# Attention's 128x128 transposes replaced by 64x64 identity products, with one copy for three of them and a new order of all units

### What is the reference?

```python
B, H, S, D = 4, 8, 768, 40
for t in range(S):
    y[:, :, t] = np.einsum('bhd,bhde->bhe', rt, state)
    Sa = np.einsum('bhde,bhe->bhd', state, at)
    state_decay = state * wt[:, :, None, :] - np.einsum('bhd,bhe->bhde', Sa, bt)
    state = state_decay + np.einsum('bhd,bhe->bhde', vt, kt)
...
x = _moe_ref(x=attention_out, **moe_kwargs)
return _moe2_ref(x=x, **moe2_kwargs)
```

### What was edited?

The units tokb, tokk, xsd and ut become sixteen 64x64 products with an identity each (minus the identity for tokb, in place of the factor -1 of its copy). tokk, tokb and tokd write columns 0, 160 and 320 of one pair of banks, and one copy on ScalarE takes all three out. tok_of is laid out by pair, the DMA copies two thirds of it into tok, and y reads the last third. upd_b now stands ahead of upd_k. All four orders are new, and so are the banks and which semaphore covers the reuse of which bank.

```diff
-ORDER_DVE = [("du2", -3), ("m1", -2), ("xt", -4), ("u", -3), ("xs", -2), ("y", -4), ("m2", -2), ("n8", -2), ("suff", 0), ("aa", -1),
-             ("ak", -1), ("rv", -3), ("decay", 0), ("ru", -3)]
-ORDER_POOL = [("bt", -1), ("t_neg", -2), ("xs2", -2), ("at", -1), ("kt", 0), ("nt0", -1), ("mt0", -1)]
-ORDER_PE = [("abk", -1), ("sol0", -2), ("tokd", -1), ("tokb", -1), ("res1", -2), ("rv", -3), ("sol1", -2), ("ru", -3), ("nn0", -1),
-            ("res2", -2), ("y_s", -3), ("n2", -1), ("y_k", -3), ("sol2", -2), ("n2t", -1), ("y_b", -3), ("m1", -1), ("res3", -2),
-            ("n4", -1), ("upd_k", -3), ("upd_b", -3), ("n4t", -1), ("sol3", -2), ("xsd", -2), ("m2", -1), ("rhs_v", -1), ("n8", -1),
-            ("rhs_a", -1), ("ut", -2), ("tokk", 0), ("m3", -1)]
-ORDER_ACT = [("rhs", -1), ("m3", -1), ("ut", -2), ("du0", -1), ("tokd", 0), ("tokb", 0), ("res1", -1), ("tokk", 0), ("du1", -1),
-             ("nn0", 0), ("res2", -1), ("n2", 0), ("n2t", 0), ("res3", -1), ("n4", 0), ("n4t", 0), ("xsd", -1)]
+ORDER_DVE = [("xs", -2), ("m2", -2), ("n8", -2), ("suff", 0), ("aa", -1), ("ak", -1), ("decay", 0), ("rv", -3), ("ru", -3), ("du2", -2), ("m1", -1), ("xt", -3), ("u", -2), ("y", -3)]
+ORDER_POOL = [("bt", 0), ("xs2", -1), ("at", 0), ("nt0", 0), ("mt0", 0), ("kt", 1), ("t_neg", 0)]
+ORDER_PE = [("m3", -2), ("tokd", -1), ("sol0", -2), ("abk", -1), ("res1", -2), ("tokk", -1), ("tokb", -1), ("rv", -3), ("sol1", -2),
+            ("nn0", -1), ("ru", -3), ("res2", -2), ("y_s", -3), ("n2", -1), ("n2t", -1), ("sol2", -2), ("upd_b", -3), ("upd_k", -3),
+            ("m1", -1), ("res3", -2), ("n4", -1), ("y_k", -3), ("n4t", -1), ("sol3", -2), ("y_b", -3), ("xsd", -2), ("m2", -1),
+            ("rhs_v", -1), ("n8", -1), ("rhs_a", -1), ("ut", -2)]
+ORDER_ACT = [("n4t", -1), ("xsd", -2), ("rhs", -1), ("ut", -2), ("m3", -1), ("du0", -1), ("res1", -1), ("tok", 0), ("du1", -1),
+            ("nn0", 0), ("res2", -1), ("n2", 0), ("n2t", 0), ("res3", -1), ("n4", 0)]
...
-                if name == "tokb":
-                    nc.scalar.mul(tok_of[n % NTOK][:, 0, :, :], src, -1.0).then_inc(done["tokb"], 1)
-                else:
-                    nc.scalar.copy(tok_of[n % NTOK][:, 1, :, :], src).then_inc(done["tokk"], 1)
-            if name == "tokd":
...
-                nc.scalar.copy(by_pair(tokd[n % NTOK]), pair_heads("tokd")).then_inc(done["tokd"], 1)
+                nc.scalar.copy(tok_of[n % NTOK][:, :, :, :].rearrange("p q i c -> p q (i c)"), bank["tokb"][:, :, 0:3 * HA * D]).then_inc(ready["tok"], 1)
...
-            if name == "tokb":
-                take(n, "ut", -2)
-                for a in range(HA):
-                    last = nc.tensor.transpose(out[:, a * P:a * P + P], bt[:, 2 * a:2 * a + 2, :].rearrange("p q t -> p (q t)"), ident[:, :])
-                    took(n, a, last, ("ut", -2))
-                last.then_inc(filled["tokb"], 1)
+            if name in ("tokd", "tokb", "tokk"):
+                src = {"tokd": decay, "tokb": bt, "tokk": kt}[name]
+                if name == "tokd":
+                    take(n, "ut", -2)
+                for a, b, par in every:
+                    c = TOK_AT[name] + a * D
+                    q = tok_half(par ^ b if name == "tokd" else par)
+                    last = mm(out[q, b, c:c + D], src[dims(b), 2 * a + par, 0:C], (neg_eye if name == "tokb" else eye)[dims(b), 0:D])
+                    if name == "tokd":
+                        took(n, 4 * a + 2 * b + par, last, ("ut", -2))
+                last.then_inc(filled[name], 1)
...
             if name == "xsd":
-                take(n, "n4", 1)
-                for a in range(HA):
-                    last = nc.tensor.transpose(out[:, a * P:a * P + P], xs[:, 2 * a:2 * a + 2, :].rearrange("p q d -> p (q d)"), ident[:, :])
-                    took(n, a, last, ("n4", 1))
+                take(n, "xt", -1)
+                for a, b, par in every:
+                    last = mm(out[own(par), b, a * D:a * D + D], xs[dims(b), 2 * a + par, 0:D], eye[dims(b), 0:D])
+                    took(n, 4 * a + 2 * b + par, last, ("xt", -1))
                 last.then_inc(filled["xsd"], 1)
...
             if name == "ut":
                 if n == NG - 1:
                     pe.wait_ge(ready["u"], 1)
-                take(n, "m2", 1)
-                for a in range(HA):
-                    last = nc.tensor.transpose(out[:, a * P:a * P + P], u[:, 2 * a:2 * a + 2, :].rearrange("p b d -> p (b d)"), ident[:, :])
-                    took(n, a, last, ("m2", 1))
+                take(n, "xsd")
+                for a, b, par in every:
+                    q = tok_half(par)
+                    last = mm(out[own(b), par, a * C:a * C + C], u[q, 2 * a + b, 0:D], eye[q, :])
+                    took(n, 4 * a + 2 * b + par, last, "xsd")
                 last.then_inc(filled["ut"], 1)
```

More of the change, by code:

```diff
@@ L38 @@
-ORDER_ACT = [("rhs", -1), ("m3", -1), ("ut", -2), ("du0", -1), ("tokd", 0), ("tokb", 0), ("res1", -1), ("tokk", 0), ("du1", -1),
-             ("nn0", 0), ("res2", -1), ("n2", 0), ("n2t", 0), ("res3", -1), ("n4", 0), ("n4t", 0), ("xsd", -1)]
-BANKS = {"abk": (True, 0), "upd_k": (True, 1), "y_s": (True, 0), "ru": (True, 1), "rv": (True, 0), "tokd": (True, 1), "m3": (True, 1), "nn0": (False, 0), "n2": (False, 0), "n2t": (False, 1), "m1": (False, 0), "n4": (False, 1), "n4t": (False, 0), "m2": (False, 0), "n8": (False, 1), "xsd": (False, 1), "ut": (False, 0), "tokb": (False, 0), "tokk": (False, 1), "y_k": (True, 0), "y_b": (True, 0), "upd_b": (True, 1)}
+ORDER_DVE = [("xs", -2), ("m2", -2), ("n8", -2), ("suff", 0), ("aa", -1), ("ak", -1), ("decay", 0), ("rv", -3), ("ru", -3), ("du2", -2), ("m1", -1), ("xt", -3), ("u", -2), ("y", -3)]
@@ new lines @@
+ORDER_POOL = [("bt", 0), ("xs2", -1), ("at", 0), ("nt0", 0), ("mt0", 0), ("kt", 1), ("t_neg", 0)]
+ORDER_PE = [("m3", -2), ("tokd", -1), ("sol0", -2), ("abk", -1), ("res1", -2), ("tokk", -1), ("tokb", -1), ("rv", -3), ("sol1", -2),
[3 rows of a table added]
+ORDER_ACT = [("n4t", -1), ("xsd", -2), ("rhs", -1), ("ut", -2), ("m3", -1), ("du0", -1), ("res1", -1), ("tok", 0), ("du1", -1),
+            ("nn0", 0), ("res2", -1), ("n2", 0), ("n2t", 0), ("res3", -1), ("n4", 0)]
+BANKS = {"abk": (True, 0), "upd_k": (True, 1), "upd_b": (True, 1), "y_s": (True, 0), "ru": (True, 1), "rv": (True, 0), "tokd": (True, 1), "m3": (True, 0),
+         "nn0": (False, 1), "n2": (False, 0), "n2t": (False, 1), "m1": (False, 0), "n4": (False, 1), "n4t": (False, 0), "m2": (False, 1), "n8": (False, 0),
+         "xsd": (True, 1), "ut": (True, 1), "tokb": (True, 1), "tokk": (True, 1), "y_k": (True, 0), "y_b": (True, 0)}
@@ L42 @@
+TOK_AT = {"tokk": 0, "tokb": HA * D, "tokd": 2 * HA * D}
 PORT_AFTER = {"kt": ("suff", 0), "mt0": ("decay", 1), "xs2": ("y", -2)}
-EMPTY = {"m3": 1, "ut": 2, "du0": 1, "r": 2, "res1": 1, "du1": 1, "rv": 2, "cp": 2, "res2": 1, "ru": 2, "du2": 1, "vb": 2, "res3": 1, "u": 1, "xsd": 1}
+EMPTY = {"m3": 1, "n8": 1, "ut": 2, "du0": 1, "r": 2, "res1": 1, "du1": 1, "rv": 2, "cp": 2, "res2": 1, "ru": 2, "du2": 1, "vb": 2, "res3": 1, "u": 1, "xsd": 1, "xt": 2}
 WARM = 22
@@ L49 @@
           "sol3", "res1", "res2", "res3", "upd_k", "upd_b", "ut", "ru", "rv", "y_k", "y_b")
-DONE = ("at", "suff", "total", "decay", "aa", "tokb", "tokk", "tokd", "xs2", "xt", "y")
-READY = ("bt", "kt", "at", "ak", "nt0", "mt0", "t_neg", "nn0", "n2", "n2t", "n4", "n4t", "n8", "m1", "m2", "m3", "xs", "xsd", "rhs", "du0", "du1",
-         "du2", "res1", "res2", "res3", "u", "ut", "ru", "rv", "rhs_v", "va", "vb", "r", "cp")
+DONE = ("at", "suff", "total", "decay", "aa", "xs2", "xt", "y")
+READY = ("bt", "kt", "at", "ak", "nt0", "mt0", "t_neg", "nn0", "n2", "n2t", "n4", "n4t", "n8", "m1", "m3", "xs", "xsd", "rhs", "du0", "du1",
+         "du2", "res1", "res2", "res3", "u", "ut", "ru", "rv", "rhs_v", "va", "vb", "r", "cp", "tok", "xt")
 def attention(nc, ctx, blk, ins, consts, x_dram, following, early):
@@ L74, in attention @@
     kt = sb("kt", [P, H, C])
-    tok_of = [sb(f"tok_of{i}", [P, 2, H, D]) for i in range(NTOK)]
-    tok = sb("tok", [P, 2, H, D])
-    tokd = [sb(f"tokd{i}", [P, H, D]) for i in range(NTOK)]
+    tok_of = [sb(f"tok_of{i}", [P, 2, 3, HA * D]) for i in range(NTOK)]
+    tok = sb("tok", [P, 2, 2, HA, D])
     aa = [sb(f"aa{i}", [P, H, C]) for i in range(2)]
@@ L95, in attention @@
     xt = [sb(f"xt{i}", [P, H, D]) for i in range(2)]
-    ident = sb("ident_a", [P, P])
     masks = sb("masks", [P, 2, HA * C])
-    eye = sb("eye", [P, C])
+    eyes = sb("eye", [P, 2, C])
+    eye, neg_eye = eyes[:, 0, :], eyes[:, 1, :]
     block = sb("block", [P, C])
@@ L153, in pair_heads, with pair_tokens @@
     def pair_heads(name):
-        return bank[name][:, :, 0:HA * D].rearrange("p q (a d) -> p q a d", a=HA)
+        c = TOK_AT.get(name, 0)
+        return bank[name][:, :, c:c + HA * D].rearrange("p q (a d) -> p q a d", a=HA)
+    def pair_tokens(name):
+        return bank[name][:, :, 0:HA * C].rearrange("p q (a t) -> p q a t", a=HA)
     def in_r(i):
```

(102 more changed lines are left out.)

15 lines of the change are left out of this document (7 added, 8 removed).

### What does the profiler show before the change?

One profiled execution on the slowest core, in us unless ns is written; L12 is line 12 of the kernel. 1 busy time (PEld: TensorE's weight loads), 2 busy tenths in 40 slices (PEclk: granted clock), 3 DMA queues, 4 the chain that ended last, 5 costly groups with the idle time before them and its releaser, 6 DMA issues.

```text
span 967.3 us, 48214 instructions
## 1 busy us (share of the span) xinstructions
PE 929.4 (96%) x21324; PEld 892.2 (92%) x21324; DVE 496.7 (51%) x930; ACT 348.4 (36%) x756; POOL 300.9 (31%) x354
## 2 busy tenths in 40 slices
PE   6899999999999968999999999999999999999998
PEld 4798888898888868999999999999999999999998
DVE  4476767676767649763344433337733223322322
ACT  3466655566655624431222211132322112212210
POOL 6466565656565533964000000029400000000000
PEclk9999999999999989999999999999999999999999
DMA  5368566678666432223000000002000000000000
GB/s 167 112 187 280 189 193 200 205 217 269 205 215 202 144 107 72 83 63 101 1 0 0 0 0 0 0 0 83 14 1 22 21 0 27 14 20 14 7 20 20
DMA packets 47936, 84.01 MB, mean 87 GB/s; under 512 B 5936, under 2 KB 27440, under 8 KB 47888
## 3 DMA queue, kind: packets, MB, share of 16 engines
q1 hardware_dynamic: 46272, 79.28, 25.9%
q0 software_dynamic: 880, 3.69, 1.2%
q10 hardware_dynamic: 736, 0.48, 0.2%
HBM read 67.69 MB, written 7.86 MB: 78 GB/s over the span
## 4 chain that ended last, share of the span: by engine, by line
PE 87%; issue 3%; DVE 3%; POOL 2%; ACT 1%; SPq 1%; DMA 1%; DVEq 0%; POOLq 0%; ACTq 0%
PE d_bank L1490 14%; PE d_bank L1504 13%; PE pp L481 11%; PE c_bank L1504 11%; PE c_bank L1490 11%; PE pr L481 9%; PE ps L481 4%; POOL at L260 2%; PE t_bank L1639 2%; PE t_bank L1626 2%; PE f_bank L1218 2%; PE ps L677 1%; PE ps L537 1%; PE c_pre L1474 1%; PE d_pre L1474 1%
## 5 line engine op out<-in xcount | busy, mean ns | idle before, releaser
L1406 ACT ACTIVATE d_h_hi<-d_bank 128x384 fp32r<-128x384 f32 x96 | 47.1, 491 | 197.3 <-PE d_bank L1490 197.3
L1443 DVE SCALAR_TENSOR_TENSOR d_h_lo<-d_bank,d_h_hi 128x384 fp32r<-128x384 f32 x96 | 53.4, 557 | 72.1 <-ACT d_h_hi L1406 72.1
L1406 ACT ACTIVATE c_h_hi<-c_bank 128x384 fp32r<-128x384 f32 x80 | 37.4, 489 | 143.9 <-PE c_bank L1490 143.9
L1504 PE MATMUL d_bank<-w_lo,d_h_hi 128*128 128x320 f32 x288 | 89.0, 309 | 0.0
L1504 PE MATMUL d_bank<-w_hi,d_h_lo 128*128 128x320 f32 x288 | 89.0, 309 | 0.0
L1504 PE MATMUL d_bank<-w_hi,d_h_hi 128*128 128x320 f32 x288 | 89.0, 309 | 0.0
L1504 PE MATMUL c_bank<-w_hi,c_h_hi 128*128 128x320 f32 x240 | 74.8, 312 | 0.0
L1504 PE MATMUL c_bank<-w_hi,c_h_lo 128*128 128x320 f32 x240 | 74.2, 309 | 0.0
L1504 PE MATMUL c_bank<-w_lo,c_h_hi 128*128 128x320 f32 x240 | 74.1, 309 | 0.0
L1455 DVE TENSOR_TENSOR d_o<-d_bank,u_all 128x320 f32<-128x320 f32 x24 | 11.8, 492 | 111.0 <-PE d_bank L1504 111.0
L1528 POOL TENSOR_TENSOR t_x_lo<-u_all,t_x_hi 128x320 fp32r<-128x320 f32 x6 | 5.1, 881 | 190.1 <-ACT t_x_hi L1523 190.1
(11 more groups left out here) (259 smaller groups left out, 2740.5 us busy)
## 6 DMA issues: line engine op xcount, KB each, us to landing
e_raw<-in_e SPq DMA_DIRECT2D x72, 256.0 KB, 4.3
r_raw<-in_c SPq DMA_DIRECT2D x24, 768.0 KB, 4.3
tok<-tok_of SPq DMA_DIRECT2D x24, 320.0 KB, 2.7
e_raw<-in_e SPq DMA_DIRECT2D x24, 260.5 KB, 4.0
va<-in_c SPq DMA_DIRECT2D x24, 160.0 KB, 2.5
vb<-in_c SPq DMA_DIRECT2D x23, 160.0 KB, 2.7
attention_out<-yout SPq DMA_DIRECT2D x92, 40.0 KB, 1.9
stage<-in_moe_w_ch POOLq DMA_DIRECT2D x4, 640.0 KB, 4.5
```

Of the source, the lines that this page charges most:

```text
L1406: nc.scalar.activation(h_hi[:, m, :], bank[m % 4][:, 0:TW], ACT.Relu).then_inc(h_hi_done, 1)
L1443: nc.vector.scalar_tensor_tensor(h_lo[:, m, :], bank[m % 4][:, 0:TW], 0.0, h_hi[:, m, :].bitcast(F32), ALU.max, ALU.subtract).then_inc(h_l ...
L1504: last = nc.tensor.matmul(bank[4 + t % 2][:, 0:E], lhs, rhs, start=(m == 0 and i == 0), stop=(m == NM - 1 and i == 2))
```

### What were the times without the change?

| | |
|---|---|
| median time of 3 runs | 968.36 us (968.33 to 969.36) |
| the profiled execution: its own time, and its span | 969.15 us, 967.3 us |
| TensorE busy over the span | 929.4 us (96%) |
| VectorE, ScalarE, GpSimd busy over the span | 496.7, 348.4, 300.9 us |
| attention's part of the span | from the start to about 360 us |

### What was predicted before the run?

It took TensorE as the limit, busy 232.63 of 240 us. Savings of 1.6 us a window less 0.75 of new waits gave net 0.8, times 24 windows about 19 us: 950 us, range 939 to 961.

### Did it help?

New time over old: 1.007, so slower.

The kernel became slower: 975.61 us (median, 974.18 to 975.98) against 968.35 us for the kernel before on the same chips. The ratio is 1.007, with a 95% interval of 1.0057 to 1.0084. The profiled execution has a span of 973.9 us, against 967.3 before.

The account below looks back on a forecast made before the run.

Parts of the forecast that it names:

- savings of 1.6 us a window: In each window: 1.1 us from cheaper TensorE units plus the waits of sol1 and for at that go, together 1.6 us.
- 64x64 products are cheaper than 128x128 transposes: Turns of xs, u, kt and bt: four transposes cost 2.7 us a window, the 64x64 products 1.6, so 1.1 less.
- two old waits would go: sol1's wait for the copy of res_b (0.3 us over the usual) and the wait for at (0.18 us) both disappear.
- sol0 would wait 0.6 us behind the copy of ut: Only m3 and tokd stand between ut and sol0 while ScalarE copies ut, then minv: sol0 waits 0.6 us.
- nn0 would wait 0.15 us: nn0 stands 2.15 us behind abk; aa, nt and hand-overs need about 2.3, so it waits 0.15 us.
- what the new order gives back: New TensorE waits in each window: 0.6 us at sol0 and 0.15 at nn0, 0.75 us in all.
- net 0.8 us a window: Savings less new waits: each window 0.8 us shorter, times 24 windows about 19 us.
- head and tail stay unchanged: The parts ahead of and behind the windows were left unchanged in the forecast.
- The strongest way to the other side: Shorter windows meet VectorE and GpSimd waits the transposes covered: 1.7 us, not 0.75; 972 us. Slower was given 0.07.

### Why was the prediction wrong?

**The main cause.** I had forecast 950 us: savings of 1.6 us a window, less 0.75 us of new waits. The new order makes TensorE wait longer for the other engines than the products save on it. From start to start, the step into y_s grew by 0.45 us, since it waits for VectorE's rv_t; the step into rhs_a by 0.23 (VectorE's xs); the step into nn0 by 0.18 (GpSimd's nt); and the turn of bt, behind which rv waits for VectorE's ak, takes 0.75 us where it takes 0.47 without that wait. The forecast had one of these four, nn0's, in its sum. With all work of VectorE, ScalarE and GpSimd in attention halved and TensorE's left alone, the changed kernel took 948.5 us and the old one 956.2: the change is a gain of 0.66 us a window. With the full work they took 975.6 and 968.4. What depends on the others' durations is 1.36 us of a window of 13.47 in the changed kernel and 0.45 of 13.22 in the old one, 0.91 us more, and 0.91 less 0.66 is the 0.25 us by which the window grew. Of the 6.6 us between the spans of the two traces, 4.7 lie in the windows; the rest is 3.1 in the head, less 1.2 behind them.

**That 64x64 products are cheaper than 128x128 transposes** was right, and about the right size. I had put the gain at 1.1 us a window. The turn of xs fell from 0.71 us and some 0.15 for the step into it to 0.35, and the step from rhs_a into the turn of u from 0.62 to 0.46; kt's turn fell from 0.56 to 0.47. Two readings were off. The old turn of xs held a wait: with the other engines halved its transposes take 0.59 us, and in the timeline of the full kernel the next unit starts 0.15 us after ScalarE's copy of nt ends (202.84 and 0.58, then 203.57). And the unit ahead of a transpose ran over three times a window and not twice: the one ahead of bt too, 0.61 us for 0.49. What u's turn saved can't be read from its step alone, since the changed kernel's loop goes round behind it. With the turns of xs and u put back as transposes the kernel took 981.1 us against 975.6.

**That two old waits would go** was half right. sol1 no longer waits for res_b behind ScalarE's copies (0.49 us after rv, 0.81 before). The stop ahead of abk, which I had put down to at alone, is there also when GpSimd's work is halved: 0.50 us after m3 in both. The old loop goes round at just that place. In the changed kernel it goes round between the turn of u and m3, and 0.72 us stand there even with everything else halved, so it seems that this cost moved and did not go. That it is the turn of the loop is argued from its place; no run shows the cause.

**That sol0 would wait 0.6 us behind the copy of ut** had the right copy and the wrong waiter. tokd, one unit earlier, takes over the bank that ut was in, so TensorE stops there, 0.36 us in the profile. sol0 then hardly waits (0.18 us from its start to that of abk, 0.49 from tokd to sol0).

**That nn0 would wait 0.15 us** was about right for nn0 and missed a stop of 0.28 us ahead of it. nn0 starts 0.14 us after nt ends, and the step into it from sol1 is 0.31 us, for 0.12 with all halved. The other stop is rv's: it takes over the bank of abk, and waits until VectorE has read it for ak. In all TensorE waits 0.47 us between abk and nn0, where I had 0.15. What I had not seen is the wait behind these: ScalarE's one copy of 0.96 us, which replaced three of about 0.43, must end before ru may take over its bank. With eight of VectorE's operations on half of the heads the wait for ak went, and ru waited 0.27 us longer for this copy instead.

**The step that failed** is what the new order gives back, 0.75 us a window, and with it "net 0.8 us a window". The sum had two waits, for sol0 and nn0, and put at nothing those of y_s for rv_t (0.45 us), of rhs_a for xs (0.23) and of rv for ak (0.28). It kept durations of the old order for the new one: I took VectorE's and GpSimd's operations at what they took before, and looked for waits only where a unit had come nearer to what it reads, hardly where it had come nearer to the last reader of its bank. Two operations grew by their new neighbours. From the groups of instructions between 60 and 300 us, the old kernel (line, engine, operation, shapes, count, busy us, mean ns):

```profile
L407 DVE TENSOR_TENSOR_SCAN decay<-e_raw,restart_p 128x520 f32<-128x520 f32 x18 | 22.4, 1242 | 0.6
L460 DVE TENSOR_TENSOR xs<-xt,suff 128x320 f32<-128x320 f32 x18 | 8.9, 492 | 2.3
```

and the changed one:

```profile
L406 DVE TENSOR_TENSOR_SCAN decay<-e_raw,restart_p 128x520 f32<-128x520 f32 x18 | 30.7, 1708 | 0.6
L462 DVE TENSOR_TENSOR xs<-xt,suff 128x320 f32<-128x320 f32 x18 | 15.9, 881 | 0.0
```

The same scan takes 0.47 us longer and the same product 0.39, 0.86 us of VectorE a window. In the changed kernel the scan of decay begins while GpSimd computes nt, and xs while it computes bt. Cut to an eighth of its columns the scan still took 0.77 us and ended 0.15 us after nt. An xs of the changed kernel that has no bt beside it, at 344.11 us, takes 0.49 us again. The guards that keep the two engines apart (`PORT_AFTER`) were left as they were: they hold back kt, mt0 and xs2, not nt0 and bt, which the new order had brought beside the scan and xs. The Trainium skill gives a reason in "SBUF — State Buffer", section "SBUF: two separate sides": a VectorE operation with two inputs in SBUF and a GpSimd operation that reads SBUF lock the same pair of ports against each other for the whole instruction. The trace agrees: both that grew read two tiles in SBUF, while ak, which reads an accumulator, kept its 0.68 us beside the same nt, as it did beside kt in the old kernel. Each of the two grew by 0.15 us less than what was left of the GpSimd operation when it started (0.47 us for 0.62, and 0.39 for 0.54).

How much a wait is worth was shown with the scan cut to one head of eight: the step from res2 to y_s fell by 0.47 us, the window by 0.45, and the kernel to 966.1 us. As the scan had grown by 0.47 us, a scan of its old duration would take this wait away too; that is an estimate, no run did it. The wait behind the longer scan was the largest new one, but it isn't shown that the two longer operations explain all: ak and the copy of ut hold TensorE at their normal durations. No run kept the two engines apart with all the work left in, so how much of the 1.36 us that would save stays open.

**That head and tail stay unchanged** was off by a few us. The first copy of rhs_b starts at 32.69 us in the old kernel and at 35.80 in the changed one, 3.1 of the 6.6 us between the two spans. The 23 windows from there to the last such copy take 309.8 us against 305.1, 4.7 us more. What follows is 1.2 us shorter. In the head the two traces differ in TensorE's granted clock. Busy time by stretch, the old kernel and then the changed one:

```profile
15.00:30.00 15.00, 8.05 (x476) 7.42 (x477) 2.44 (x8) 4.09 (x12) 5.92 (x6) 1.00 0.24 72
30.00:45.00 15.00, 14.58 (x752) 13.69 (x749) 8.15 (x17) 7.64 (x17) 7.88 (x8) 0.89 0.42 144
```

```profile
15.00:30.00 15.00, 8.42 (x406) 7.80 (x401) 3.16 (x7) 3.34 (x8) 5.22 (x5) 0.77 0.25 74
30.00:45.00 15.00, 14.33 (x785) 13.83 (x783) 7.08 (x15) 6.09 (x13) 6.19 (x7) 0.77 0.26 83
```

Both come out of a stretch in which TensorE worked little more than half of the time: between 15 and 30 us it stops inside units for 0.6 to 2.6 us, four times in each kernel and for nothing that the profile shows, 6.9 us in all in the old kernel and 6.3 in the changed one. The clock is at its lower level, 1.2 GHz, from 29.9 to 33.3 us in the old kernel and from 23.1 to 36.8 in the changed one. There a unit of 64x64 float32 products takes 0.85 us in place of 0.47 to 0.50. The slow clock alone does not explain the result: it leaves the 4.7 us of the windows, which run at the full clock. That it explains the 3.1 us of the head is likely but not shown: no run changed the head by itself.

**The strongest way to the other side** that I had named, waits on VectorE and GpSimd chains that the transposes had covered, is what happened, with a part that I had not named: two VectorE operations themselves grew. It gave waits of 1.7 us against savings of 1.6, a window 0.1 us longer, and 972 us (by its own sum 971). The window grew by 0.25 us and the head by 3.1, and the kernel took 975.6 us. I gave slower a chance of 0.07. The rows for it were in the old timeline: each new neighbour pair of VectorE and GpSimd could have been written down from the two lists of orders.

### What carries over to other kernels?

When one in-order engine is 97% busy and the order around it is changed, don't count a shorter unit as a gain until each wait behind it is laid out anew: what it reads, and also whose bank or buffer it takes over. Lay out the other engines' operations in time too, and look at which run side by side: here VectorE operations that read two tiles in SBUF took 0.4 to 0.5 us longer beside a GpSimd product, and guards written for the old order guarded the wrong pairs. To learn whether an order or the engine's own work holds a loop, halve the work of all other engines in both kernels and compare: here that turned a loss of 7 us into a gain of 8 us.

### What did the runs show of the hardware that was not expected?

- A decay scan over 65 columns beside a GpSimd product took 0.77 us and one over 520 columns 1.71 us, against 1.24 us for 520 columns alone. Cut to 260 columns it took 1.43 us. The three ended 0.15, 0.55 and 1.09 us after the product: little or nothing of the scan seems to be done while the product runs.
- Four float32 transposes of 128x128 take 0.58 us from start to start, and the 64x64 unit ahead of them 0.13 to 0.15 us more than usual. Sixteen 64x64 products take 0.47 us, and 0.35 us where only 40 columns of weights are loaded.
- TensorE stops for about 0.2 us at the place where its loop goes round, with nothing to wait for that the profile shows: the kernel before, with all of the others halved, shows it 19 times. From its view of waits:

```profile
PE pp L497 <- issue: 3.4, 19, 0.2
```
